# Attention, receptance and the first batch's down product in plain float32, weight splits in the first batch's slots, and another order of the lead

## The chip, the core and the metric

The kernel runs on one core of a Trainium2 chip. Its engines are TensorE (PE), VectorE (DVE), ScalarE (ACT), GpSimd (POOL) and SyncE (SP, which here only issues transfers). The metric is the device time of one run in microseconds, as the median of several runs.

## The reference, cut to what matters

There are four batches of 1,088 tokens. Each goes through linear attention with quadratic features, a channel mix with a token shift, and a gated layer that mixes over tokens.

```python
# attention: 4 heads of 32; phi(x) = outer(S1 x, S2 x), 64 features
kv = einsum('bhsf,bhsd->bhfd', phi(k), v); z = sum(phi(k), axis=2)
x = einsum('bhsf,bhfd->bhsd', phi(q), kv) / (einsum('bhsf,bhf->bhs', phi(q), z) + 1e-6)
# channel mix on x of 128 channels, x_prev is x one token earlier
xk = mu_k * x + (1 - mu_k) * x_prev;  xr = mu_r * x + (1 - mu_r) * x_prev
k = maximum(xk @ w_k, 0)                                # 1,024 wide
y = sigmoid(xr @ w_r) * ((k * k) @ w_v)
# gated layer
h = maximum(y @ w_in, 0); u, v = h[..., :512], h[..., 512:]
v_n = (v - mean(v)) / sqrt(var(v) + 1e-6)
out = (u * (w_spatial @ v_n + b_spatial)) @ w_out
```

## The kernel before, in words

**Split precision.** Most products take operands of type float32r. To keep accuracy an operand x is held as two parts, `x_hi` (x rounded by a copy) and `x_lo = x - x_hi`, and `three` (L1121) adds the three products hi.hi, lo.hi and hi.lo in one bank: three matmul instructions with a weight load each. ACT makes the hi parts (line L531 is its copy helper), DVE or POOL the lo parts. The keys' projection (`k_project`, L1143) and the features times values (`k_values`, L1157) are plain float32 matmuls already.

**Tiling.** A batch's tokens stand in three groups of 384, 384 and 320. A group of the channel mix is eight *slots*, one for each 128 of the 1,024 hidden channels, so a batch has 24 slots (`SLOTS`). In a slot PE does `up` (three matmuls), and two slots later `down` (three matmuls into bank `Dn`); between them ACT takes the relu and DVE and ACT make the square and its two parts `k2_hi` and `k2_lo` (names `k_hi`, `k_lo` in the rows). Slot 3 of a group has `receptance` on `xr`.

**Attention of the next group** is laid into the slots. For each of two pairs of heads, `q_expand` makes the two feature factors. Its input `qhl` holds hi in partitions 0 to 63 and lo in 64 to 127, so it needs two matmuls for each factor, with `sq_hi` and `sq_lo`. ACT copies one factor out, DVE multiplies (`q_features`, L882), ACT and DVE split the result (`qf_hi`, `qf_lo`), and `attend` (three matmuls) multiplies it with the split `kv`. ACT copies numerator and denominator out (`q_out`), DVE divides (L894, L897) and mixes to `xk` and `xr`, which are both split. The dict `Attention` says in which slot each step stands: in the first batch in slots 0 to 6 of a group, later in slots 0 to 7.

**Stages.** *Lead*: features of all keys, kv, and attention of the first group. *First*: the 24 slots of batch 0, no spatial mixing. *Full* (twice, in a loop): the 24 slots of batch i together with the value projection, normalisation and spatial mixing (`mix_step`, 12 units of nine steps of two or three matmuls) of batch i-1. The value projection and normalisation fill slots 0 to 11, called the *head* here; the rest of the spatial mixing fills slots 12 to 23, the *tail*. *Final*: the same for the last batch without a next one; *last*: the spatial part of the last batch.

**Weights.** In the lead ACT makes wk_hi, wv_hi and after them wr, win and wout hi; DVE makes the lo parts of wk and wv, POOL those of wr, win and wout. The spatial weights are eight slabs of 128x1088 and a last one of 64 rows. Their raw values go through eight staging slots that share memory with the normalised values. POOL issues their transfers, four at first and each other one when a slot is free; ACT makes the hi part of slabs 0 to 3 and the last, POOL copies slabs 4 to 7, and POOL makes all lo parts (`ws_lo`, L477). ACT and PE wait for all of it at the end of *first*.

**What sets the order.** Nothing is scheduled by a tool. Each engine's instructions stand in the order of its own block and wait on semaphores, so an instruction that waits holds up all that stand behind it. The banks are three that go round (`A`), two for spatial sums, and one each for out, down and attention (`Q`).

Of the kernel before, what the change touches and what calls it, by code (L numbers as in the profile page):

```python
# [5 lines left out]
F32 = mybir.dt.float32  # L30
# [4 lines left out]
D = H * HD  # L35
# [25 lines left out]
class Attention:  # L61

    def __init__(self, features, attend, take, divide, mix, mix_split, q_hi, q_lo):
# [100 lines left out]
def a_order(kind):  # L164
# [3 lines left out]
    if kind == "lead":  # L168
        o = [("kproj", 0), ("kproj", 1), ("b", -1, 0), ("b", -1, 1), ("kproj", 2)]
# [39 lines left out]
HI_POOL = [4, 5, 6, 7]  # L209
# [4 lines left out]

def wait(eng, sem, value):

    if isinstance(value, int) and value <= 0:
        return
    eng.wait_ge(sem, value)


def build(nc, qT, kT, vx, s12, x_mu, w_k, w_v, w_r, w_in, w_out, wsT, b_sp, outT):
# [25 lines left out]
    wk = [put(f"wk_{x}", [P, FF], F32R) for x in ("hi", "lo")]  # L248
    wv = [put(f"wv_{x}", [P, NFF, D], F32R) for x in ("hi", "lo")]
    win = [put(f"win_{x}", [P, FF], F32R) for x in ("hi", "lo")]  # L250
    wout = [put(f"wout_{x}", [P, NC, D], F32R) for x in ("hi", "lo")]
    wr = [put(f"wr_{x}", [P, D], F32R) for x in ("hi", "lo")]
    sq = [put(f"sq_{x}", [P, 2, P], F32R) for x in ("hi", "lo")]
    sk = put("sk", [P, 2 * H * R], F32)
    kv_hi = put("kv_hi", [P, PAIRS, P], F32R)
    kv_f, kv_lo = value_and_lo("kv", [P, PAIRS, P])
# [12 lines left out]
    stage_at = [norm_at + 4 * S * n for n in range(8)]  # L269
    assert 8 * S <= HALF * (NT + FULL)  # L270
# [4 lines left out]
    sq_f = put("sq_f", [P, 2, P], F32, at=u_at)  # L275
# [20 lines left out]
    xr_at = cursor[0]  # L296
    xr_hi = put("xr_hi", [P, GMAX], F32R)
    xr_f, xr_lo = value_and_lo("xr", [P, GMAX])
# [21 lines left out]
    def stage(name, n, shape):  # L320
        return put(name, shape, F32, at=stage_at[n])
    raw_wk = stage("raw_wk", 0, [P, FF])
    raw_wv = stage("raw_wv", 1, [P, NFF, D])
    raw_wr = stage("raw_wr", 2, [P, D])
    raw_wout = put("raw_wout", [P, NC, D], F32, at=stage_at[2] + 4 * D)
    raw_win = stage("raw_win", 3, [P, FF])
    WS_SLOT = [4, 5, 6, 7, 0, 1, 2, 3, 4]
    raw_ws = [stage(f"raw_ws{s}", WS_SLOT[s], [P, S]) for s in range(NT)]
    raw_bias = stage("raw_bias", 5, [P, S])

# [1049 lines left out]
```

## Time and profile before

| what | us |
|---|---|
| median of 3 runs (555.18 to 557.28) | 557.12 |
| span of the profiled execution | 554.9 |
| lead, 0 to the first `up` | 36.07 |
| first batch | 83.99 |
| two full batches, from 120.06 | 122.5 and 121.4 |
| final and last, from 363.96 | 191.0 |
| PE busy | 479.6 (86%) |
| DVE busy | 356.4 (64%) |
| ACT busy | 278.8 (50%) |
| POOL busy | 117.3 (21%) |

Matmuls are pipelined, so an instruction's duration contains latency; the time that a stream of them takes is read from the distance between starts (the pitch). The granted clock has two levels, 1.2 and 2.4 GHz. The view of the clock has no event before 39.48 us, so its 1.00 for the lead is no reading: there the pitch tells the level.

### The profile page before, as it was taken

Reading aid. Unit: us, or ns where it says so; the run is one execution under the profiler, and the core shown is the slowest. Engines: PE = TensorE matmul, PEld = TensorE weight load, DVE = VectorE, ACT = ScalarE, POOL = GpSimd, SP = SyncE. Lnnn points to the kernel's source line nnn. Section 1 sums busy time; section 2 is a strip of 40 time slices with the busy share of each in tenths; the row PEclk is TensorE's granted clock in tenths of the full one; section 3 lists DMA queues with packets and bytes.
Section 4 is the critical chain, followed back from the end, with each engine's and each line's share of the span. In section 5 each row is a group of like instructions: output and inputs, shape, how many; then the busy total and the mean of one; then the engine's idle time right before and its main releaser. Section 6 shows DMA issues by size and latency. Waiting matters only on the chain.

```text
span 554.9 us, 7909 instructions
## 1 busy us (share of the span) xinstructions
PE 479.6 (86%) x2640; PEld 454.8 (82%) x2640; DVE 356.4 (64%) x634; ACT 278.8 (50%) x603; POOL 117.3 (21%) x139
## 2 busy tenths in 40 slices
PE   4836668868889999988889999989599999899996
PEld 3735567757789999977879999968489999799996
DVE  6476897679984753679985643689884543684311
ACT  2357754788664333458563334378454433452211
POOL 1033892015530000005420000016410000281000
PEclk9998676879889999999899999999999999999999
DMA  9501811000020010010120100010000000000000
GB/s 258 178 24 42 246 24 30 0 24 2 28 83 1 1 44 2 15 35 0 45 65 0 28 14 0 14 36 1 1 1 0 15 1 16 12 2 0 15 15 12
DMA packets 13933, 18.48 MB, mean 33 GB/s; under 512 B 1360, under 2 KB 11984, under 8 KB 13904
## 3 DMA queue, kind: packets, MB, share of 16 engines
q1 hardware_dynamic: 12384, 13.09, 8.1%
q0 software_dynamic: 1376, 5.02, 2.7%
q8 instruction: 16, 0.26, 0.2%
q14 instruction: 13, 0.11, 0.1%
q10 hardware_dynamic: 144, 0.00, 0.0%
HBM read 15.88 MB, written 2.23 MB: 33 GB/s over the span
## 4 chain that ended last, share of the span: by engine, by line
PE 63%; DVE 18%; ACT 10%; issue 5%; POOL 1%; DMA 1%; SPq 0%; DVEq 0%; ACTq 0%
PE bank L1123 18%; PE bank L1125 17%; PE bank L1124 17%; PE bank L1157 4%; DVE k_lo L946 4%; DVE bn L970 2%; ACT k L633 2%; DVE val L980 2%; DVE den L894 2%; PE bank L1252 2%; PE bank L1253 1%; DVE qf_lo L887 1%; PE bank L1143 1%; DMA qraw<-qT 1%; DVE xk_lo L911 1%
## 5 line engine op out<-in xcount | busy, mean ns | idle before, releaser
L1123 PE MATMUL bank<-ws_hi,vn_hi 128*128 128x384 f32 (+1 forms) x384 | 127.9, 333 | 1.7 <-POOL vn_lo L511 1.2
L1125 PE MATMUL bank<-ws_hi,vn_lo 128*128 128x384 f32 (+1 forms) x384 | 126.9, 331 | 0.0
L1124 PE MATMUL bank<-ws_lo,vn_hi 128*128 128x384 f32 (+1 forms) x384 | 126.9, 330 | 0.0
L1123 PEld LDWEIGHTS bank<-ws_hi,vn_hi 128*128 128x128 f32 x384 | 72.9, 190 | 3.8 <-POOL vn_lo L511 2.1
L1124 PEld LDWEIGHTS bank<-ws_lo,vn_hi 128*128 128x128 f32 x384 | 72.9, 190 | 0.7
L1125 PEld LDWEIGHTS bank<-ws_hi,vn_lo 128*128 128x128 f32 x384 | 72.9, 190 | 0.0
L633 ACT ACTIVATE k<-bank 128x384 f32<-128x384 f32 (+1 forms) x96 | 45.0, 469 | 55.0 <-PE bank L1125 53.5
L504 POOL TENSOR_TENSOR rstd<-mv,scalars 128x1 f32<-128x1 f32 x36 | 8.2, 227 | 302.6 <-DVE mv L974 302.6
L665 ACT ACTIVATE u<-bank 128x384 f32<-128x384 f32 (+1 forms) x48 | 22.7, 473 | 84.5 <-PE bank L1125 84.4
L946 DVE TENSOR_TENSOR k_lo<-k,k_hi 128x384 fp32r<-128x384 f32 (+1 forms) x96 | 58.6, 614 | 2.4 <-ACT k L642 1.2
L531 ACT ACTIVATE gt_hi<-gt 128x384 fp32r<-128x384 f32 (+1 forms) x52 | 26.3, 506 | 52.1 <-PE bank L1125 35.4
L998 DVE TENSOR_TENSOR gt<-bank,u 128x384 f32<-128x384 f32 (+1 forms) x48 | 25.5, 530 | 39.2 <-PE bank L1253 39.2
L1123 PE MATMUL bank<-k_hi,wv_hi 128*128 128x384 f32 (+1 forms) x96 | 35.5, 370 | 16.9 <-DVE k_lo L946 11.2
L1123 PE MATMUL bank<-xk_hi,wk_hi 128*128 128x384 f32 (+1 forms) x96 | 35.3, 368 | 16.4 <-DVE xk_lo L911 16.0
L1004 DVE TENSOR_TENSOR gt_lo<-gt,gt_hi 128x384 fp32r<-128x384 f32 (+1 forms) x48 | 25.6, 533 | 36.7 <-ACT gt_hi L531 36.5
L640 ACT ACTIVATE k_hi<-k 128x384 fp32r<-128x384 f32 (+1 forms) x96 | 48.1, 501 | 1.5
L511 POOL TENSOR_TENSOR vn_lo<-val,vn_hi 128x512 fp32r<-128x512 f32 x32 | 42.7, 1335 | 5.8 <-ACT vn_hi L531 5.7
L894 DVE RECIPROCAL den<-den 128x192 f32<-128x192 f32 (+1 forms) x24 | 30.1, 1266 | 17.6 <-ACT den L621 17.6
L1123 PEld LDWEIGHTS bank<-k_hi,wv_hi 128*128 128x128 f32 x96 | 19.7, 205 | 21.2 <-DVE k_lo L946 13.4
L1123 PEld LDWEIGHTS bank<-xk_hi,wk_hi 128*128 128x128 f32 x96 | 20.1, 209 | 19.3 <-issue 17.4
L980 DVE TENSOR_SCALAR val<-val,mv,rstd 128x512 f32<-128x512 f32 x36 | 31.6, 876 | 4.4 <-POOL rstd L506 2.8
L1124 PE MATMUL bank<-xk_lo,wk_hi 128*128 128x384 f32 (+1 forms) x96 | 34.0, 354 | 0.0
(145 smaller groups left out, 1084.6 us busy)
## 6 DMA issues: line engine op xcount, KB each, us to landing
raw_ws<-wsT POOLq DMA_DIRECT2D x8, 544.0 KB, 6.2
qraw<-qT SPq DMA_DIRECT2D x16, 192.0 KB, 3.4
kraw<-kT SPq DMA_DIRECT2D x4, 544.0 KB, 4.6
vraw<-vx SPq DMA_DIRECT2D x4, 520.0 KB, 4.5
outT<-ob SPq DMA_DIRECT2D x8, 192.0 KB, 1.9
qraw<-qT SPq DMA_DIRECT2D x8, 160.0 KB, 3.0
outT<-ob SPq DMA_DIRECT2D x4, 160.0 KB, 1.8
raw_ws<-wsT POOLq DMA_DIRECT2D x2, 272.0 KB, 6.5
```

What stands on the lines that cost most here:

```text
L511: g_.tensor_tensor(vn_lo[t][:, :], value_tile(t)[:, :], vn_hi[t][:, :].bitcast(F32), ALU.subtract) \
L531: return sc.activation(dst, src, ACT.Copy)
L633: sc.activation(r[(g * NFF + j) % 3][:, 0:n], pb[:, 0:n], ACT.Relu) \
L640: last = sc.activation(k2_hi[b3][:, 0:n], r[b3][:, 0:n], ACT.Square)
L894: v_.reciprocal(den[:, cols], den[:, cols]).then_inc(sm["den_inv"], 1)
L946: v_.tensor_tensor(k2_lo[at % 3][:, 0:n], r[at % 3][:, 0:n], f32(k2_hi[at % 3][:, 0:n]), ALU.subtract) \
L980: v_.tensor_scalar(value_tile(t)[:, :], value_tile(t)[:, :], mv[:, t, 0:1], rstd[:, t:t + 1], ALU.subtract, ALU.mult).then_inc(sm["vn_set" ...
L998: v_.tensor_tensor(gt[unit % 2][:, 0:n], mix_bank(kind, unit)[:, 0:n], u[c][:, 0:n], ALU.mult) \
L1004: v_.tensor_tensor(gt_lo[unit % 2][:, 0:n], gt[unit % 2][:, 0:n], f32(gt_hi[:, 0:n]), ALU.subtract) \
L1123: mm(dst, w[0], x[0], start=start, stop=False)
L1124: mm(dst, w[0], x[1], start=False, stop=False)
L1125: return mm(dst, w[1], x[0], start=False, stop=stop)
```

## The change

It does the following.

1. `q_expand`, `attend` and `receptance` use plain float32 operands and one matmul in place of the split ones. `q_expand` reads `qraw` itself; its two products take partitions 0 to 63 and 64 to 127. All splits of q, qf, kv and xr go.
2. In batch 0 `down` is one float32 matmul with the raw `w_v`, so its square is one operation, on ACT in even slots and on DVE in odd ones. `k2_hi` and `k2_lo` are not made there.
3. The raw weights land where their lo part will be (`value_and_lo`), so no staging slots are needed. SP issues all weight transfers. ACT makes the hi parts and DVE the lo parts, between the slots of batch 0 by two tables. POOL does none of it.
4. Lead: k is loaded in three pieces, q is queued ahead of v; all three key projections stand first, then both q products; wv's split moves to slots 20 and 21. Eight matmuls on zeros stand ahead of everything on PE. The denominator is copied out before the numerator, and the reciprocal waits for it alone. ACT loads its table with a sigmoid at the start.
5. The loops over the full batches are written out, so semaphore values are constants. PE waits for each spatial slab when it first uses it.

```diff
+FIRST_SQUARES = "AD" * (UPS // 2)
+SQUARES = "".join("B" if at in (2, 4, 5, 6) else "S" for at in range(UPS))
...
+FIRST_HI = {0: "win", 1: "wout", 2: ("ws", 0), 4: ("ws", 1), 6: ("ws", 2), 8: ("ws", 3), 10: ("ws", 4),
...
+FIRST_LO = {0: "ones", 1: "win", 2: "wout", 3: ("ws", 0), 5: ("ws", 1), 7: ("ws", 2), 9: ("ws", 3), 11: ("ws", 4),
...
-    ws_lo = [put(f"ws_lo{s}", [P, S], F32R) for s in range(FULL)]
+    raw_ws, ws_lo = zip(*[value_and_lo(f"ws{s}", [P, S]) for s in range(FULL)])
...
@@ PE: q_expand, attend
-                mm(a[:, 0:n], sq[0][:, 0, :], qhl[:, p, 0:n], start=True, stop=False)
-                mm(a[:, 0:n], sq[1][:, 0, :], qhl[:, p, 0:n], start=False, stop=True)
+                mm(a[:, 0:n], sq[0:64, 0, :], qraw[0:64, p, 0:n], start=True, stop=True)
                 pb = bank(("b", g, p))
-                mm(pb[:, 0:n], sq[0][:, 1, :], qhl[:, p, 0:n], start=True, stop=False)
-                mm(pb[:, 0:n], sq[1][:, 1, :], qhl[:, p, 0:n], start=False, stop=True).then_inc(sm["a_full"], 1)
+                mm(pb[:, 0:n], sq[64:128, 1, :], qraw[64:128, p, 0:n], start=True, stop=True) \
+                    .then_inc(sm["a_full"], 1)
...
-                pe.wait_ge(sm["qf_lo_set"], PAIRS * G + p + 1)
-                to, _, hi, lo = pair_place(kind, p)
-                three(to[:, 0:n], (kv_hi[:, p, :], kv_lo[:, p, :]), (hi[:, 0:n], lo[:, 0:n]), True, True) \
-                    .then_inc(sm["nd_full"], 1)
+                pe.wait_ge(sm["qf_set"], PAIRS * G + p + 1)
+                to, f = pair_place(kind, p)
+                mm(to[:, 0:n], kv[:, p, :], f[:, 0:n], start=True, stop=True).then_inc(sm["nd_full"], 1)
@@ PE: down
+                if squares(e) == "A":
+                    pe.wait_ge(sm["k2_hi_set"], scalar_squares(e))
+                else:
+                    pe.wait_ge(sm["k2_lo_set"], vector_squares(e))
+                if squares(e) in "AD":
+                    mm(Dn[:, 0:n], raw_wv[:, j, :], r[e % 3][:, 0:n], start=j == 0, stop=j == NFF - 1) \
+                        .then_inc(sm["down_used"], 1)
@@ PE: receptance
-                three(pb[:, 0:n], (wr[0][:, :], wr[1][:, :]), (xr_hi[:, 0:n], xr_lo[:, 0:n]), True, True) \
-                    .then_inc(sm["a_full"], 1)
+                mm(pb[:, 0:n], wr[:, :], xr[:, 0:n], start=True, stop=True).then_inc(sm["a_full"], 1)
@@ PE: lead
+                pe.wait_ge(sm["warm_set"], 1)
+                for _ in range(WARM):
+                    mm(O[:, :], y_hi[:, 0:P], y_hi[:, 0:512], start=True, stop=True)
@@ ACT: slots
+                if not spatial and at in FIRST_HI:
+                    split_hi(FIRST_HI[at])
...
-            if kind == "first":
-                act.wait_ge(sm["wsp_lo"], FULL + 2)
@@ DVE: slots
+                if not spatial and at in FIRST_LO:
+                    split_lo(FIRST_LO[at])
@@ each engine
-        with pe.Fori(1, B - 1) as i:
+        for i in range(1, B - 1):
             stages(i, "full")
```

PE in the lead, from its start to the attention of the first group, before (`sk,kraw` is the keys' projection, `kp` the key features):

```order
L1143 MATMUL bank<-sk,kraw 128x64 x6
L1170 MATMUL bank<-qhl,sq_hi 128x384
L1171 MATMUL bank<-qhl,sq_lo 128x384
L1173 MATMUL bank<-qhl,sq_hi 128x384
L1174 MATMUL bank<-qhl,sq_lo 128x384
L1143 MATMUL bank<-sk,kraw 128x64 x2
L1157 MATMUL bank<-vraw,kp 128x65 x6
L1123 MATMUL bank<-qf_hi,kv_hi 128x384
L1124 MATMUL bank<-qf_lo,kv_hi 128x384
L1125 MATMUL bank<-qf_hi,kv_lo 128x384
```

The same stretch of PE now:

```order
L1204 MATMUL bank<-y_hi 128x512 x8
L1063 MATMUL bank<-sk,kraw 128x64 x8
L1063 MATMUL bank<-sk,kraw 64x64
L1090 MATMUL bank<-qraw,sq 128x384
L1092 MATMUL bank<-qraw,sq 128x384
L1077 MATMUL bank<-vraw,kp 128x65 x6
L1100 MATMUL bank<-qf,kv 128x384
```

The four matmuls of a q pair have become two and the three of an attend one, the third key projection has moved ahead of the q products, and the eight on zeros are new.

DVE in the first batch, slots 2 to 5 of the first group, before (`k_lo` is the lo part of a square, `den` the denominator):

```order
L887 TENSOR_TENSOR gt_lo<-gt_158,gt_hi 128x384
L946 TENSOR_TENSOR k_1_lo<-k_1_126,k_hi_130 128x384
L946 TENSOR_TENSOR k_2_lo<-k_2_128,k_hi_131 128x384
L894 RECIPROCAL den<-den 128x192
L946 TENSOR_TENSOR k_0_lo<-k_0_124,k_hi_129 128x384
L894 RECIPROCAL den<-den 128x192
L897 TENSOR_TENSOR xT<-xT,den 128x384
```

The same slots of DVE now:

```order
L748 TENSOR_TENSOR win_lo<-win,win_hi 128x1024
L867 TENSOR_TENSOR k_1_135<-k_1_135 128x384
L748 TENSOR_TENSOR wout_lo<-wout,wout_hi 128x512
L819 RECIPROCAL den<-den 128x192
L748 TENSOR_TENSOR ws_lo<-ws_58,ws_hi_49 128x1088
L867 TENSOR_TENSOR k_0_133<-k_0_133 128x384
L819 RECIPROCAL den<-den 128x192
L823 TENSOR_TENSOR xT<-xT,den 128x384
```

A k_lo in every slot has become a square in every second one, and the lo parts of the weights stand between.

## Rows read from the trace of the kernel before

**Rows 1.** The page's 40 slices: busy tenths, granted clock, GB/s moved.

```profile
POOL 1033892015530000005420000016410000281000
PEclk9998676879889999999899999999999999999999
GB/s 258 178 24 42 246 24 30 0 24 2 28 83 1 1 44 2 15 35 0 45 65 0 28 14 0 14 36 1 1 1 0 15 1 16 12 2 0 15 15 12
```

**Rows 2.** Windows: length; busy us (count) of PE, PEld, DVE, ACT, POOL; clock; DMA; GB/s.

```profile
0.00:36.07 36.07, 17.23 (x68) 16.05 (x69) 22.32 (x48) 12.61 (x23) 6.97 (x13) 1.00 0.55 168
36.07:120.06 83.99, 59.04 (x243) 52.98 (x244) 62.52 (x82) 57.98 (x123) 35.83 (x22) 0.76 0.21 61
242.60:286.00 43.40, 37.07 (x183) 32.95 (x183) 39.14 (x72) 31.74 (x70) 19.37 (x26) 0.96 0.12 34
286.00:364.00 78.00, 76.19 (x478) 75.44 (x478) 43.75 (x87) 31.96 (x74) 0.00 (x0) 1.00 0.06 17
364.00:409.00 45.00, 36.32 (x184) 31.34 (x184) 40.45 (x73) 32.02 (x71) 18.69 (x26) 1.00 0.04 12
409.00:461.00 52.00, 51.53 (x305) 51.21 (x306) 25.74 (x51) 20.34 (x45) 0.00 (x0) 1.00 0.01 5
461.00:555.00 94.00, 87.16 (x523) 84.56 (x521) 40.02 (x70) 28.68 (x59) 17.05 (x26) 1.00 0.03 11
```

**Rows 3.** Timeline of the lead: start, us, engine, line, operation, out<-in, count, idle before.

```profile
9.11 0.84 ACT L531 ACTIVATE qhl<-qraw 128x768 fp32r<-128x768 f32 x1 [1.73 <-DMA qraw<-qT]
...
15.07 8.13 PE L1157 MATMUL bank<-vraw,kp 128*128 128x65 f32 x36
...
28.28 2.56 DVE L894 RECIPROCAL den<-den 128x192 f32<-128x192 f32 x2 [0.56 <-ACT den L621]
...
34.38 0.96 DVE L876 TENSOR_TENSOR qhl<-qraw,qhl 64x768 fp32r<-64x768 f32 x1
...
36.53 0.52 PE L1124 MATMUL bank<-xk_lo,wk_hi 128*128 128x384 f32 x1
36.85 0.52 PE L1125 MATMUL bank<-xk_hi,wk_lo 128*128 128x384 f32 x1
```

**Rows 4.** Timeline of PE in a full batch: 22 split matmuls, then float32 ones.

```profile
174.81 0.34 PE L1124 MATMUL bank<-ws_lo,vn_hi 128*128 128x384 f32 x1
...
178.52 0.34 PE L1125 MATMUL bank<-ws_hi,vn_lo 128*128 128x384 f32 x1
...
179.22 1.45 PE L1157 MATMUL bank<-vraw,kp 128*128 128x65 f32 x12
180.47 0.42 PE L1123 MATMUL bank<-y_hi,win_hi 128*128 128x384 f32 x1
```

**Rows 5.** Timeline of PE: float32 matmuls on 128, then on 64 partitions.

```profile
193.93 1.00 PE L1157 MATMUL bank<-vraw,kp 128*128 128x65 f32 x8
...
194.86 0.66 PE L1157 MATMUL bank<-vraw,kp 64*128 64x65 f32 x4
...
195.45 0.44 PE L1123 MATMUL bank<-y_hi,win_hi 128*128 128x384 f32 x1
```

**Rows 6.** First batch: two groups of its lines; the timeline's wk_lo and a ws_lo.

```profile
L946 DVE TENSOR_TENSOR k_lo<-k,k_hi 128x384 fp32r<-128x384 f32 (+1 forms) x23 | 18.1, 802 | 1.2 <-ACT k L642 1.2
L640 ACT ACTIVATE k_hi<-k 128x384 fp32r<-128x384 f32 (+1 forms) x24 | 12.0, 501 | 0.4
...
25.36 1.22 DVE L826 TENSOR_TENSOR wk_lo<-raw_wk,wk_hi 128x1024 fp32r<-128x1024 f32 x1 [0.52 <-ACT wk_hi L531]
43.34 2.48 POOL L477 TENSOR_TENSOR ws_lo<-raw_ws,ws_hi 128x1088 fp32r<-128x1088 f32 x1 [9.86 <-ACT ws_hi L531]
```

**Rows 7.** Timeline of DVE in a full batch's head: splits that the change removes.

```profile
246.78 0.56 DVE L887 TENSOR_TENSOR qf_lo<-qf,qf_hi 128x384 fp32r<-128x384 f32 x1 [0.31 <-ACT qf_hi L531]
...
256.17 1.27 DVE L887 TENSOR_TENSOR qf_lo<-qf,qf_hi 128x384 fp32r<-128x384 f32 x1 [0.30 <-ACT qf_hi L531]
...
270.42 0.82 DVE L876 TENSOR_TENSOR qhl<-qraw,qhl 64x640 fp32r<-64x640 f32 x1
```

More of the change, by code:

```diff
@@ L212, with kind_of, r_use @@
 LO_DVE = [t for t in range(NT) if t not in LO_POOL]
+def kind_of(i):
+    return "first" if i == 0 else "full" if i < B - 1 else "final"
+def r_use(i, g):
+    return a_use(i, ("r", g), kind_of(i))[1] + 1
 def wait(eng, sem, value):
-    if isinstance(value, int) and value <= 0:
-        return
-    eng.wait_ge(sem, value)
+    if value > 0:
+        eng.wait_ge(sem, value)
 def build(nc, qT, kT, vx, s12, x_mu, w_k, w_v, w_r, w_in, w_out, wsT, b_sp, outT):
@@ L301, in build @@
                  put(f"xk1_{n}_lo", [P, GMAX], F32R, at=u_at + 4 * GMAX * (2 * n + 1))) for n in range(2)]
-    kab = put("kab", [P, 2, 3, H * R], F32, at=xr_at)
+    kab = [put(f"kab{g}", [P, 2, 3, H * R], F32) for g in range(NG)]
     qraw = put("qraw", [P, PAIRS, GMAX], F32)
-    qhl = put("qhl", [P, PAIRS, GMAX], F32R)
-    qf_hi = put("qf_hi", [P, GMAX], F32R)
-    qf, qf_lo = value_and_lo("qf", [P, GMAX])
+    qf = put("qf", [P, GMAX], F32)
     xT = put("xT", [P, 1 + GMAX], F32)
@@ L519, in _ @@
         pool.wait_ge(sm["scalars_set"], 1)
-        pool.wait_ge(sm["wsp_lo"], FULL + 2)
-        norm(0)
-        with pool.Fori(1, B) as i:
+        for i in range(B):
             norm(i)
@@ L554, in spatial_weights @@
[L554 to L566 removed]
+        act.wait_ge(sm["scalars_set"], 1)
@@ new lines, in _, with weight_hi, split_hi @@
+        sc.activation(den[:, 0:1], scalars[:, 0:1], ACT.Sigmoid)
+        def weight_hi(dst, src, loaded, value, done):
+            act.wait_ge(sm[loaded], value)
+            copy(dst, src).then_inc(sm[done], 1)
+        def split_hi(what):
+            if what == "win":
+                weight_hi(win[0][:, :], raw_win[:, :], "w_in", 16, "win_hi_set")
+            elif what == "wout":
+                weight_hi(wout[0][:, :, :], raw_wout[:, :, :], "w_out", 16, "wout_hi_set")
+            elif what == "wv":
+                weight_hi(wv[0][:, :, :], raw_wv[:, :, :], "w_v", 16, "wv_hi_set")
+            elif what == "both":
+                weight_hi(ws_both[:, :], raw_both[:, :], "w_sp8", 32, "both_hi")
+            elif what == "bias":
+                weight_hi(ws_bias[:, :], raw_bias[:, :], "w_b", 32, "bias_hi")
+            else:
+                s = what[1]
+                weight_hi(ws_hi[s][:, :], raw_ws[s][:, :], f"w_sp{s}", 16, "wsp_hi")
@@ new lines, in bias_ones, with split_lo @@
+        def bias_ones():
+            v_.memset(vn_bias[64:128, :].bitcast(F32), 0.0).then_inc(sm["cleared"], 1)
+            dve.wait_ge(sm["cleared"], 1)
+            for at in (BIAS_HI, BIAS_LO):
+                v_.memset(vn_bias[at:at + 1, :].bitcast(F32), 1.0).then_inc(sm["ones_set"], 1)
+        def split_lo(what):
+            if what == "ones":
+                bias_ones()
+            elif what == "win":
+                weight_lo(win[1][:, :], raw_win[:, :], win[0][:, :], "win_hi_set", 1, "win_lo_set")
+            elif what == "wout":
+                weight_lo(wout[1][:, :, :], raw_wout[:, :, :], wout[0][:, :, :], "wout_hi_set", 1, "wout_lo_set")
+            elif what == "wv":
+                weight_lo(wv[1][:, :, :], raw_wv[:, :, :], wv[0][:, :, :], "wv_hi_set", 1, "wv_lo_set")
+            elif what == "both":
+                weight_lo(ws_both[64:128, :], raw_both[64:128, :], ws_both[64:128, :], "both_hi", 1, "both_lo")
+            elif what == "bias":
+                weight_lo(ws_bias[96:128, :], raw_bias[96:128, :], ws_bias[96:128, :], "bias_hi", 1, "bias_lo")
+            else:
+                s = what[1]
+                weight_lo(ws_lo[s][:, :], raw_ws[s][:, :], ws_hi[s][:, :], "wsp_hi", s + 1, "wsp_lo")
@@ L1078, in stages @@
                     square_lo(at - 1)
[L1079 to L1080 removed]
                 if j == 0:
[L1082 removed]
+                    mix_r(G - 1, tok(g)[1], g)
                 if spatial and 1 <= at <= NT:
@@ L1110, in _ @@
         stages(0, "first")
-        with dve.Fori(1, B - 1) as i:
+        for i in range(1, B - 1):
             stages(i, "full")
```

485 lines of the change are left out of this document (193 added, 292 removed).

## The prediction, made before the changed kernel ran

> **What bounds the kernel now.** I read the slices first, then the windows by stage, then the waits and the timeline of the stages that were not dense. The slices show one engine that differs from the rest: POOL works hard in slices 3 to 8 and hardly later, and exactly there the granted clock falls to 6 to 8 tenths [rows 1]. The windows put numbers to it [rows 2]. The lead (0 to 36.07 us) and the first batch (36.07 to 120.06, 83.99 us) come before the first spatial mixing. In the first batch no engine is the bound by itself: PE is busy for 59.0 of 84 us at a mean clock of 0.76, DVE for 62.5, ACT for 58.0, POOL for 35.8. In a full batch two parts differ: a head of 43.4 us in which DVE is busy for 39.1 (it sets the pace, PE has gaps), and a tail of 78.0 us in which PE is busy for 76.2 at full clock (PE alone sets the pace). The final batch has the same head, 45.0 us, and a tail of 52.0 us with PE busy for 51.5; the last stage is 94.0 us, PE 87.2. So time can come out of the lead and the first batch through any engine, out of a head through DVE alone, and each nanosecond added to PE in a tail is paid in full.
>
> **Price of a plain float32 matmul.** No row has one with 384 columns, so I bound it. The feature-by-value product is float32 with 65 columns; each of its matmuls stands as two instructions. At the full level twelve take 180.47 - 179.22 = 1.25 us, 0.104 each [rows 4]; at the half level 36 take 8.13, 0.226 each [rows 3]. Since that follows the clock, it is array time: 0.104 us is 250 columns at 2.4 GHz, 0.226 is 271 at 1.2 GHz. A load of 128 and 65 moving columns are 193; with the moving columns passed twice they are 258. I read it as two passes an instruction, four a matmul. A split-precision instruction with 384 columns has a pitch of (178.52 - 174.81)/21 = 0.177 us [rows 4], and 0.32 at the half level (36.53 to 36.85) [rows 3]; three are 0.53. A float32 matmul of 384 columns is then 4 x 160 ns = 0.64 us with the weight loads hidden, 0.75 with two loads of 53 ns exposed; the low end, two instructions at the pitch of the others, is 0.35. I take 0.70, by the twelve-instruction row. So **each float32 replacement of three split matmuls costs PE +0.17 us** (-0.18 to +0.22).
>
> The two q products are float32 too, each on 64 partitions. Before, four split matmuls: 0.71 us. After, four instructions of 0.35: 1.40. Besides, they use half the array's rows. A row shows what that costs: the eight instructions on 128 rows from 193.93 would end by pitch at 194.76, the first on 64 rows starts at 194.86, and after the fourth, due to end at 195.28, the next comes at 195.45 [rows 5]: about 0.27 us for going over and back. I take 0.3, so 1.7 for the pair, +1.0 if the products run one after the other. They read different halves of the rows and write different banks, so the second may start under the first: three instruction times, 1.35, +0.64. I take **+0.8 a pair** (bounds +0.3, four instructions at 0.177 with the change-over, and +1.2 with loads exposed).
> The Trainium skill (TensorEngine Tiling (Array Packing), Key Properties) says that a change of tiling mode drains the engine, which speaks against this edit, and that different tiles can load and multiply in parallel, which speaks for it. The 0.27 us agrees with the first; no run here shows the second. By the first alone the pair is +1.0, by the second alone 1.05 - 0.71 = +0.34; the latter is part of a rival below.
>
> **Lead, 36.07 us before.** Off the path go the q splits (ACT 0.84 us at 9.11 with DVE's half behind it, which also stood ahead of the second feature product, and DVE 0.96 at 34.38, ahead of xk_lo) [rows 3], the splits of kv and of wv. Step by step after: q is queued ahead of v, so it lands some 2 us before the 9.1 at which ACT started on it, at 7.0 to 7.5; two pairs 3.2 us (6 at the half level) give 10.5 or 13.3; the 36 kv instructions 3.7 or 8.1; mask 0.7; two float32 attends 1.4 or 2.7; the last denominator copied by 1.0 later; two reciprocals 2.56 [rows 3]; multiply, mix, xk_hi, xk_lo 2.7 with no POOL beside them. That is 22.6 with the clock up and 31 with it down. The eight warm-up matmuls on zeros (8 x 0.43 at the half level, begun at about 1.5 us) are to raise the clock; but the kv row shows 8.1 us of dense float32 that left it at the half level. I take 26: **-10 us** (-5 to -13). wk's split (DVE 1.22) lies under kv. If the warm-up does nothing it costs nothing: the first third of k may land about a microsecond before it ends, but q, which the chain waits for, lands later than both.
>
> **First batch, 83.99 us before.** DVE: the 23 k_lo go (18.1 us) [rows 6], six qf_lo and three xr_lo at 0.56 [rows 7], three q splits at 0.9: -25.8, leaving 36.7. Added are 12 squares at 0.55, eight ws_lo at 1.3 (wk_lo's 1.22 [rows 6] for 1,088 columns), win, wout, wv, both halves of the last slab and the ones: 6.6 + 10.4 + 7.1 = +24. But k_lo's mean was 802 ns here where its own cost is about 0.55: 31% of it was lost while POOL was at work. POOL's ws_lo took 2.48 us each [rows 6]; after, POOL has nothing in this stage. Taking the same 31% off the 36.7 gives 25 + 24 = 49 us (61 if nothing is got back). ACT loses 12.0 us of k_hi [rows 6], half its squares (5.9) and 7 of small splits and gains 7 of weights: 40. PE at full clock: up 12.0, 24 float32 downs 15.8 (16 x 0.70 + 8 x 0.58), six pairs 9.7, attends 4.0, receptance 2.0, k products 1.9, kv 3.7: 49. So PE and DVE stand level at 49. A stage paced by one engine took 43.40/39.14 = 1.11 times that engine; the old first batch took 84/62.5 = 1.34 [rows 2]. With POOL's chain gone and two equal engines in lockstep I take 1.2: 59 us, **-25** (-8 to -29). Weights: SP now issues all of them; at the 258 GB/s of the first slice [rows 1] the 9.5 MB up to the third q chunk, the last in that queue, have landed by 37 us; it is wanted in slot 8, at about 45. A slab not yet landed would stop ACT's order; slab 7 is due at 35 and used after 60.
>
> **Full and final batches.** In a head DVE loses three qf_lo, two xr_lo and a q split (0.56, 1.27, 0.82 among the rows [rows 7]; the 1.27 met POOL, and that collision moves to the next operation): 3.6 us of own cost, and about 1.1 of waiting for qf_hi. PE there gains three pairs and three attends, partly in DVE's path: -3 (0 to -4.7). A tail of a full batch has three pairs, three attends and one receptance: 2.4 + 0.5 + 0.2 = +3.1 (-0.2 to +4.5). The final batch's tail has one of each: +1.1. Sum: 2 x (+0.1) - 1.9 = **-2** (-14 to +11). The unrolled loop: 0; the final batch, already straight code with constant waits, had a head of 45.0 against 43.4 in the loop. The last stage is unchanged.
>
> **Sum.** 554.9 - 10 - 25 - 2 = 517.9 us of span. The median of the runs, 557.1, is 2.2 above the profiled span: 520.
>
> **Rivals.** (a) Lockstep stays: DVE gets back half of its stretch (55) and the first batch keeps the ratio 1.34: 74, lead 29, batches +3: 554.9 - 7 - 10 + 3 + 2.2 = 543. For it: in the old stage waits chained PE, ACT and DVE with none full. Against: two hops a slot (k_hi, k_lo) go, and POOL's.
> (b) Slower: float32 work leaves the clock at the half level. Then the lead takes 31 and PE's 49 us become 98 in the first batch, PE-bound; the pairs cost their high end, +10: 554.9 - 5 + 14 + 10 + 2.2 = 576. It decides from the point where 49 x (1 + s) exceeds 84 + 5 - 10: a share s over 60% of the stage at the half level. The old stage had 48% (mean 0.76); kv's 8.1 us speak for it. Against: half of PE's work is still the split matmuls, and PE would be denser than before.
> (c) The q halves overlap fully and the change-over hides: a pair is 3 x 0.35 = 1.05, +0.34, batches -10, first batch 49 x 1.11 = 54, lead 23: 554.9 - 13 - 30 - 10 + 2.2 = 504. Two-row-group work is not in the trace.
>
> **How the numbers follow.** Forecast 0.69, (a) 0.13, (b) 0.06, (c) 0.12. The forecast alone spans 508 to 536; taking in about half of (a) and of (c) gives 505 to 542, with about 0.19 outside. Half a per cent, 2.8 us, is about what a measurement can tell from no change. Faster 0.92, same 0.02, slower 0.06.
>
> **What would show it.** The first up product at 24 to 28 us; the second batch's at 80 to 90; POOL empty until then; the mean clock of the first batch above 0.85; DVE operations there at 0.55 us instead of 0.80; a float32 instruction of 384 columns at a pitch of 0.32 to 0.38; tails of the full batches longer by 2 to 4 us and heads shorter by 2 to 4. Wrong if the clock stays down in the first batch, if a q pair costs over 1.2 us more, or if ACT is found waiting for a weight slab.

## The result

The changed kernel takes 534.22 us (median of 4 runs, 533.05 to 539.56) against 556.15 us before: a ratio of 0.963 (95% interval 0.957 to 0.969). The forecast was 520 with a range of 505 to 542. The sign is right and the time lies in the range, but 14 us above the point. The profiled execution spans 530.9 us, 24.0 less than before, where the sum said 37. Here and below a run more than 1.5% above the fastest of its kernel stays out of the ratio, while the median takes in every run.

### The profile page after: what moved, and what is told of

Read it like the earlier page. It is cut to its first block, busy times and chain, and to the rows that moved or that the text cites. A ratio compares the mean times of both kernels' runs of the same rounds, so it can differ in the third digit from the quotient of the medians.

```text
span 530.9 us, 6937 instructions
## 1 busy us (share of the span) xinstructions
PE 474.9 (89%) x2588; PEld 421.9 (79%) x2588; DVE 309.2 (58%) x576; ACT 242.8 (46%) x516; POOL 74.5 (14%) x111
## 3 DMA queue, kind: packets, MB, share of 16 engines
q1 hardware_dynamic: 14144, 18.66, 11.7%
## 4 chain that ended last, share of the span: by engine, by line
PE 66%; DVE 18%; ACT 7%; issue 4%; DMA 3%; SPq 1%; POOL 1%; DVEq 0%; ACTq 0%
PE bank L1041 18%; PE bank L1043 17%; PE bank L1042 17%; PE bank L1077 3%; PE bank L1090 3%; DVE den L819 3%; DVE val L911 2%; DVE k_lo L878 2%; PE bank L1100 2%; DMA kraw<-kT 2%; PE bank L1185 2%; PE bank L1124 2%; DVE bn L901 2%; PE bank L1186 2%; PE bank L1063 1%
## 5 line engine op out<-in xcount | busy, mean ns | idle before, releaser
L1041 PE MATMUL bank<-ws_hi,vn_hi 128*128 128x384 f32 (+1 forms) x384 | 130.5, 340 | 1.6 <-POOL vn_lo L483 1.2
L1041 PE MATMUL bank<-xk_hi,wk_hi 128*128 128x384 f32 (+1 forms) x96 | 41.3, 430 | 13.9 <-DVE xk_lo L845 13.9
L501 ACT ACTIVATE gt_hi<-gt 128x384 fp32r<-128x384 f32 (+1 forms) x48 | 24.2, 505 | 52.7 <-PE bank L1043 38.0
L878 DVE TENSOR_TENSOR k_lo<-k,k_hi 128x384 fp32r<-128x384 f32 (+1 forms) x72 | 43.1, 599 | 1.7
L590 ACT ACTIVATE k_hi<-k 128x384 fp32r<-128x384 f32 (+1 forms) x72 | 36.2, 503 | 1.7
L1041 PEld LDWEIGHTS bank<-xk_hi,wk_hi 128*128 128x128 f32 x96 | 18.4, 191 | 20.6 <-issue 16.3
L1043 PE MATMUL bank<-xk_hi,wk_lo 128*128 128x384 f32 (+1 forms) x96 | 32.2, 335 | 0.0
L1042 PE MATMUL bank<-xk_lo,wk_hi 128*128 128x384 f32 (+1 forms) x96 | 32.1, 334 | 0.0
L863 DVE TENSOR_TENSOR k<-k 128x384 f32<-128x384 f32 (+1 forms) x60 | 31.2, 521 | 0.0
## 6 DMA issues: line engine op xcount, KB each, us to landing
ws<-wsT SPq DMA_DIRECT2D x8, 544.0 KB, 10.8
```

The lines of the kernel that those rows point to most:

```text
L590: last = sc.activation(k2_hi[b3][:, 0:n], r[b3][:, 0:n], ACT.Square)
L863: v_.tensor_tensor(x, x, x, ALU.mult).then_inc(sm["k2_set"], 1)
L878: v_.tensor_tensor(k2_lo[e % 3][:, 0:n], r[e % 3][:, 0:n], f32(k2_hi[e % 3][:, 0:n]), ALU.subtract) \
L1041: mm(dst, w[0], x[0], start=start, stop=False)
L1042: mm(dst, w[0], x[1], start=False, stop=False)
L1043: return mm(dst, w[1], x[0], start=False, stop=stop)
```

## The profile after, stage by stage

First the page's slices, as in [rows 1]. POOL is empty up to slice 6, as forecast, and the clock of the first batch (slices 2 to 6) is at 8 to 9 tenths. But the clock has a dent at slice 10, and there and at slice 19 stand 113 and 107 GB/s where [rows 1] has 28 and 45: transfers that come in one burst. (Slices count from 0.)

```profile
POOL 0000000543000000164100000044500000470000
PEclk9898998999799999998989999999999999999999
GB/s 234 353 147 69 48 30 0 26 1 3 113 1 0 1 37 24 14 26 1 107 7 2 1 0 61 0 19 19 1 1 1 16 0 16 13 1 1 15 16 12
```

The windows by stage (columns as in [rows 2]) say how much each stage gave. Heads and tails are cut here where slot 12 begins, a little later than in [rows 2]; two rows of before with that cut come first.

```profile
242.60:288.30 45.70, 38.97 (x194) 34.86 (x195) 40.89 (x75) 33.20 (x73) 19.37 (x26) 0.96 0.16 44
288.30:364.00 75.70, 74.30 (x469) 73.53 (x467) 42.00 (x83) 30.50 (x71) 0.00 (x0) 1.00 0.03 10
```

After:

```profile
0.00:23.31 23.31, 13.12 (x74) 10.36 (x75) 12.87 (x34) 7.03 (x14) 0.80 (x7) 0.96 0.92 277
23.31:86.20 62.89, 49.67 (x212) 32.86 (x212) 46.38 (x73) 40.60 (x79) 0.00 (x0) 0.93 0.28 83
86.20:130.80 44.60, 40.73 (x190) 32.31 (x189) 36.58 (x68) 30.85 (x66) 18.83 (x26) 0.96 0.03 8
130.80:215.20 84.40, 77.27 (x463) 73.80 (x461) 37.89 (x76) 27.60 (x63) 0.00 (x0) 0.96 0.10 28
215.20:258.60 43.40, 40.08 (x189) 32.57 (x190) 36.35 (x70) 30.80 (x67) 18.96 (x26) 0.96 0.04 12
258.60:344.00 85.40, 78.10 (x464) 74.63 (x462) 37.95 (x76) 27.59 (x63) 0.00 (x0) 0.96 0.10 28
344.00:386.80 42.80, 38.88 (x189) 31.55 (x190) 37.44 (x70) 31.02 (x67) 18.89 (x26) 1.00 0.04 12
```

| stage | before | after | moved by | forecast |
|---|---|---|---|---|
| lead | 36.07 | 23.31 | -12.8 | -10 |
| first batch | 83.99 | 62.89 | -21.1 | -25 |
| three heads | 139.4 | 130.8 | -8.6 | -9 |
| two full tails | 151.3 | 169.8 | +18.5 | +6.2 |
| final tail and last | 144.1 | 144.1 | 0.0 | +1.1 |

Four lines are within 4 us of the forecast. One is not: the tails of the full batches grew by 9 us each, three times what I had summed. Slot 12, their first, took 6.4 us in both full batches before and takes 14.2 and 15.1 now. The waits of PE in that stretch have one entry of that size (us in total, times, longest):

```profile
PE bank L1063 <- DMA kraw<-kT: 5.8, 1, 5.8
```

The timeline there (start, us, engine, line, operation, out<-in, count, idle before) shows what stands ahead of that transfer:

```profile
130.73 0.49 DVE L813 TENSOR_TENSOR qf<-bank,qf 128x320 f32<-128x320 f32 x1 [0.88 <-ACT qf L501]
...
131.25 1.25 SPq L414 DMA_DIRECT2D qraw<-qT  x2
...
132.61 0.52 SPq L399 DMA_DIRECT2D kraw<-kT  x1
...
137.23 1.51 PE L1063 MATMUL bank<-sk,kraw 128*128 128x64 f32 x6 [5.76 <-DMA kraw<-kT]
...
138.97 0.52 PE L1042 MATMUL bank<-ws_lo,vn_hi 128*128 128x384 f32 x1
...
139.28 0.52 PE L1043 MATMUL bank<-ws_hi,vn_lo 128*128 128x384 f32 x1
```

The feature product on DVE ends at 131.22. Only then may SP issue the q transfer of the next batch, and only behind it the k transfer, which lands 4.6 us after its issue. PE, due at about 131.5, stands for 5.76 us and goes on at the half level (pitch 0.31 to 0.32 where the dense stretch has 0.177) until 140.9. Before, the k transfer of this batch went out at 153.36, 13.7 us ahead of slot 12:

```profile
149.41 1.29 SPq L412 DMA_DIRECT2D qraw<-qT  x2
153.36 0.36 SPq L400 DMA_DIRECT2D kraw<-kT  x1
```

The reason is in two lines of the change. Before, a q transfer waited for the split of q, an early copy (`q_lo`). Now PE's products read `qraw` itself, and the transfer waits for the feature product that DVE makes from the second of them (`qf_set`), in slot 11; and `load_kv` stands behind that `load_q` on SP, as it did before.

## Experiments

**Theory and rivals.** The theory is that this queue on SP is the miss (*queue*). Against it stands a *cover*: something else is late at the same place and would make PE wait all the same. For what is left of the miss there are the clock and DVE's order in the first batch. All ratios are to the kernel before.

| kernel | median us (runs) | ratio, 95% interval |
|---|---|---|
| k_ahead | 519.93 (518.46 to 520.80) | 0.935, 0.931 to 0.938 |
| two_q | 522.82 (518.31 to 532.07) | 0.937, 0.930 to 0.944 |
| before_late | 575.95 (575.15 to 581.69) | 1.038, 1.028 to 1.048 |
| no_warm | 538.57 (534.40 to 539.66) | 0.966, 0.961 to 0.971 |
| warm12 | 516.93 (516.42 to 518.88) | 0.928, 0.921 to 0.936 |
| q128 | 523.98 (518.40 to 529.95) | 0.932, 0.922 to 0.942 |
| all_act | 533.01 (531.12 to 534.17) | 0.959, 0.956 to 0.963 |
| all_act12 | 515.19 (514.93 to 519.83) | 0.927, 0.920 to 0.934 |
| head_f32 | 514.50 (511.48 to 515.80) | 0.924, 0.916 to 0.932 |
| fill | 513.62 (512.98 to 514.47) | 0.922, 0.916 to 0.927 |
| best | 512.85 (512.04 to 518.29) | 0.920, 0.914 to 0.925 |
| best2 | 507.53 (505.86 to 507.67) | 0.909, 0.905 to 0.914 |

### k_ahead: the k transfer ahead of the q transfer

```diff
             if lead:
+                load_kv(i + 1)
                 load_q(i + 1, 0)
-                load_kv(i + 1)
                 load_q(i + 1, 1)
```

> The changed kernel with one swap on SP: the transfers of the next batch's k and v are issued ahead of that batch's first q transfer. Theory (queue): q is now read in place, so its transfer waits for the second feature product of the slot before the k projection (DVE, 131.23 us), and k, queued behind it, lands 6 us late; PE stands still for 5.76 us in each full batch and starts again at the half level of the clock. Then slot 12 of a full batch falls from 14.2 and 15.2 us to about 6.5 and 7, the median from 534.2 to 518 (515 to 521). Rival (cover): something else is late at the same place (v, the key features on DVE, or the normalisation that the k buffer waits for); then slot 12 keeps over 10 us and the median is 526 to 532.

It measured 519.9, 14.3 us less, within the 515 to 521 expected. In the first full batch k is now issued at 123.92, in slot 9, as soon as POOL has made the lo part of a normalised value that it waits for (`vn_lo`, done at 123.83; the row is of the timeline):

```profile
123.92 0.33 SPq L399 DMA_DIRECT2D kraw<-kT  x1
```

The tails are 76.7 us each, the first of them by its window:

```profile
135.30:212.00 76.70, 75.30 (x464) 72.15 (x463) 37.95 (x76) 27.51 (x63) 0.00 (x0) 1.00 0.06 16
```

Against 84.4 and 85.4 us that is 7.7 and 8.7 us, 16.4 in all, of which the two waits themselves are 11.7 and the rest is the clock behind them. The queue was the miss in the tails; of the 16.4 us the span kept 12.6 (530.9 to 518.3), since the first batch grew by 4.5, which is the subject of fill below. By the starts of the slots about 1.1 us remains in each tail against before.

### two_q: two buffers for q, the old order of the transfers

```diff
-    qraw = put("qraw", [P, PAIRS, GMAX], F32)
+    qraws = [put(f"qraw{n}", [P, PAIRS, GMAX], F32) for n in range(2)]
...
-            wait(sp, sm["qf_set"], PAIRS * (b * NG + g))
+            wait(sp, sm["qf_set"], PAIRS * (b * NG + g - 1))
+            qraw = qraws[(b * NG + g) % 2]
...
```

> The changed kernel with two buffers for q instead of one, transfers in the old order, so the q transfer waits for the group before last and no longer holds up k behind it. Theory (queue): the same gain as with the swap, 518 (515 to 521), since only the release of the q buffer was late. Rival (order of the transfers itself, or DMA load): k still lands after 135 us in the first full batch, and the median stays above 528.

Its tails are 76.7 us as well, and k is again issued in slot 9, 33.1 us into the batch as in k_ahead. So the stall takes both, the late release of the q buffer and the place of k behind it; either edit alone undoes it. The median is 522.8, 1.8 us above the 521 expected at most, and the runs spread over 14 us. In the profiled one the lead took 29.6 us in place of 23.3; no_warm and warm12 are about that.

### before_late: the late release alone, in the old kernel

```diff
             wait(sp, sm["q_lo"], count)
+            if g == 0:
+                wait(sp, sm["qf_lo_set"], PAIRS * b * NG)
```

> The kernel before, with one wait added on SP: the first q transfer of the next batch, and with it k and v behind it, also waits for the last feature split (qf_lo) of the batch that runs, which is about when the changed kernel releases its q buffer. Theory (queue): that wait alone costs the old kernel what it costs the new one: slot 12 of the full batches grows from 6.4 us to 12 to 15 us, the median from 556.9 to 568 to 573. Rival (the stall needs something else of the change): slot 12 stays below 8 us and the median within 2 us of 556.9.

It costs the old kernel 18.7 us (575.95 against 557.23 in the same runs). Slots 12 take 15.9 and 17.3 us. In the second batch PE waits there:

```profile
PE bank L1145 <- DMA kraw<-kT: 7.5, 1, 7.5
```

So one wait on SP, without any of the rest of the change, makes a stall of this size (a little more than expected, 568 to 573).

### no_warm and warm12: the matmuls on zeros

no_warm, on the changed kernel:

```diff
-WARM = 8
+WARM = 0
```

warm12, on k_ahead:

```diff
-WARM = 8
+WARM = 12
```

> The changed kernel without the eight matmuls on zeros at the start of PE. Theory (the zeros raise the clock): the key projections, both q pairs and the 36 feature-by-value matmuls run at the half level: 36 of them take 8.1 us in place of 4.4, the q pairs 2.6 in place of 1.3, the first up product comes at 27 to 30 us in place of 23.3, the median is 538 to 541. Rival (the projections raise it by themselves): the first up product by 24.5 us and the median within 1 us of 534.2.

> The changed kernel with the k transfer ahead of q and twelve matmuls on zeros in place of eight. Eight raised the clock in the profiles of three kernels and not in that of the kernel with two q buffers, whose first up product then came at 29.6 us in place of 23.3. Theory (eight are at the edge): with twelve the first up product comes by 24 us and all runs lie within 517 to 520.5, median 518.5; the four more take 1.7 us of PE before q has landed, so they cost under 1 us. Rival (it is not the number): the runs spread by over 4 us again, or the median rises above 521.

In the changed kernel's profile the key projections run at the full level right behind the zeros, the halves of a q pair start together, and the 36 instructions of the feature-by-value products take about half of the 8.13 us of [rows 3]:

```profile
1.31 3.57 PE L1204 MATMUL bank<-y_hi 128*128 128x512 f32 x8 [1.31 <-POOL y_hi L468]
...
4.72 2.22 PE L1063 MATMUL bank<-sk,kraw 128*128 128x64 f32 x18
...
7.46 0.56 PE L1090 MATMUL bank<-qraw,sq 64*128 64x384 f32 x1 [0.51 <-DMA qraw<-qT]
...
7.46 0.59 PE L1092 MATMUL bank<-qraw,sq 64*128 64x384 f32 x1
...
10.11 4.37 PE L1077 MATMUL bank<-vraw,kp 128*128 128x65 f32 x36 [1.09 <-DMA vraw<-vx]
...
23.31 0.66 PE L1041 MATMUL bank<-xk_hi,wk_hi 128*128 128x384 f32 x1 [6.49 <-DVE xk_lo L845]
```

In no_warm the 36 take 8.13 us and the first up product comes at 28.9. The same happened in two_q, behind the same eight zeros:

```profile
4.89 3.92 PE L1064 MATMUL bank<-sk,kraw 128*128 128x64 f32 x18
...
11.60 8.13 PE L1078 MATMUL bank<-vraw,kp 128*128 128x65 f32 x36
```

In head_f32, below, the key projections took 3.92 us too; there the clock rose at 10.9 us, in time for the 36, and the first up product came at 24.5.

So the lead is 5.6 us shorter where the clock is up by the 36 (23.3 against 28.9; the medians differ by 4.4, with overlapping intervals of the ratio). Of the six profiles with eight zeros the key projections ran at the full level in four, and the 36 in five. With twelve the first up product came at 23.7, no earlier than with eight where eight work. The runs lie within 2.5 us of each other, as k_ahead's do, and the median is 516.9, 3.0 below k_ahead and lower than I expected, but the intervals of the two ratios overlap. All five profiles with twelve have the 36 at the full level; against five of six with eight, that shows no difference. The Trainium skill (TensorE: Matmul & The Clock Gate, What's actually happening) says that the number of matmuls at the low level at a kernel's start differs from run to run; the rows agree, as far as kernels with the same start on PE can show it.

### q128: the two q products one after the other on 128 partitions

```diff
-                mm(a[:, 0:n], sq[0:64, 0, :], qraw[0:64, p, 0:n], start=True, stop=True)
+                mm(a[:, 0:n], sq[:, 0, :], qraw[:, p, 0:n], start=True, stop=True)
```

and the same for the second, on top of k_ahead.

> The changed kernel with the k transfer ahead of q, and each q product on all 128 partitions (the other half of its weights is zero), so the two products of a pair run one after the other, with no change to 64 rows. Theory (the halves run side by side): a pair goes from about 0.94 us with its change-over to 1.28 (four instructions of 0.32); PE sets the pace in the tails, seven pairs there and some of the other seventeen are paid: median from 519.9 to 522 to 526. Rival (the change to 64 rows costs what the overlap gains): within 1.5 us of 519.9.

The times don't decide: the five runs go from 518.4 to 530.0, the two shortest (518.4 and 519.0) are no longer than k_ahead's, and the interval of the ratio takes in all of k_ahead's. The two profiles do, for the stages behind the first batch: from the second batch on it is 430.5 us here against 427.5, +3.0. A pair in the tail of k_ahead, then one here, each from the last spatial matmul to the second matmul behind the pair:

```profile
309.61 0.30 PE L1186 MATMUL bank<-ws_bias,vn_bias 97*128 97x320 f32 x1
309.84 0.59 PE L1090 MATMUL bank<-qraw,sq 64*128 64x384 f32 x1
309.85 0.59 PE L1092 MATMUL bank<-qraw,sq 64*128 64x384 f32 x1
310.27 0.48 PE L1090 MATMUL bank<-qraw,sq 64*128 64x384 f32 x1
310.27 0.48 PE L1092 MATMUL bank<-qraw,sq 64*128 64x384 f32 x1
310.69 0.41 PE L1041 MATMUL bank<-k_hi,wv_hi 128*128 128x320 f32 x1
310.94 0.31 PE L1042 MATMUL bank<-k_lo,wv_hi 128*128 128x320 f32 x1
```

```profile
312.26 0.31 PE L1186 MATMUL bank<-ws_bias,vn_bias 97*128 97x320 f32 x1
312.41 0.81 PE L1090 MATMUL bank<-qraw,sq 128*128 128x384 f32 x2
313.06 0.81 PE L1092 MATMUL bank<-qraw,sq 128*128 128x384 f32 x2
313.41 0.60 PE L1041 MATMUL bank<-k_hi,wv_hi 128*128 128x320 f32 x1
313.85 0.31 PE L1042 MATMUL bank<-k_lo,wv_hi 128*128 128x320 f32 x1
```

Less the pitches of the two ordinary 320-column matmuls (0.147 each) a pair is 310.94 - 309.61 - 0.29 = 1.04 us on two row halves, 313.85 - 312.26 - 0.29 = 1.30 on all rows, and 0.71 split, before. The halves run at the same time. The 1.04 is two steps of 0.42 us and 0.20 around them. In the lead of the changed kernel, where halves follow halves without a change, the later steps are 0.32 (8.18 to 8.50), so my estimate is 0.64 for the products and 0.40 for the change-over there and back. The Trainium skill (TensorEngine Tiling (Array Packing), Key Properties) has both rules, the drain and the tiles side by side; the rows show the second to outweigh the first, by 0.26 us a pair.

### all_act and all_act12: no squares on DVE in the first batch

```diff
-FIRST_SQUARES = "AD" * (UPS // 2)
+FIRST_SQUARES = "A" * UPS
```

all_act on the changed kernel, all_act12 on warm12.

> The changed kernel with all 24 squares of the first batch on ACT, none on DVE. Theory (DVE's order): in the first batch PE waits 9.8 us, in four places, for squares that stand on DVE behind a weight split or a reciprocal; on ACT they follow the relu at once, so the first batch falls from 62.9 to 54 to 57 us and the median to 526 to 528. Rival (level load): ACT, busy for 40.6 us, gets 6 more and its relus come later; the stage stays at 61 to 65 us and the median within 2 us of 534.2.

> The kernel with k ahead of q and twelve zero matmuls, with all squares of the first batch on ACT. With eight zero matmuls and the old order of k this moved the first batch from 62.9 to 61.4 us and the median by 1.2 us, less than its runs can tell. Theory (level load): PE's waits for squares on DVE (8.5 us in the kernel with twelve zero matmuls) become waits for xk_lo and ACT, and the median stays within 1.5 us of 516.9. Rival (DVE's order is part of the miss): the first batch is shorter by 3 us or more and the median 512 to 514.5.

PE's waits in the first batch, with those of the changed kernel first:

```profile
PE bank L1041 <- DVE xk_lo L845: 6.5, 1, 6.5
PE bank L1124 <- DVE k L867: 9.8, 4, 3.6
```

and of all_act:

```profile
PE bank L1041 <- DVE xk_lo L845: 11.6, 3, 6.5
PE bank L1124 <- ACT k L588: 2.1, 4, 0.9
```

(6.5 us of each xk_lo entry lie ahead of the first up product.) The 9.8 us for squares are gone, 7 came back as waits for xk_lo and for squares on ACT, and the stage fell by 1.5 us. My expectation of all_act was wrong. That the engines are level, so that the order decides which of them is late, fits these waits but is not shown by them alone. all_act12 moved the median by 1.7 us, which the runs can't tell from nothing; its first batch is 4.8 us shorter in the profile, but 4.4 of that are two slots at the full clock (6.4 us) that warm12 ran at the half level (10.8), which is the subject of fill.

### head_f32: float32 down products in the heads too

```diff
-SQUARES = "".join("B" if at in (2, 4, 5, 6) else "S" for at in range(UPS))
+SQUARES = "A" * 12 + "S" * 12
```

with memory of its own for the raw w_v, which the heads now read, and PE's wait for w_v's lo part 12 slots later, on top of k_ahead.

> The changed kernel with the k transfer ahead of q, and with the float32 down product and one square on ACT also in slots 0 to 11 of the three later batches. It takes 12 splits and eight squares, some 11 us, off DVE in each head and adds 12 x 0.11 us to PE. Theory (DVE still sets the pace of a head): each head falls from 42.7 to 39 to 41 us, the median from 519.9 to 511 to 516. Rival (PE sets it by now): heads of 42.5 to 44.5 us and a median of 519 to 524.

The second full batch's head, of k_ahead and then of head_f32:

```profile
212.00:254.70 42.70, 38.83 (x189) 31.47 (x190) 37.32 (x70) 30.98 (x67) 18.89 (x26) 1.00 0.14 39
```

```profile
209.00:249.20 40.20, 39.18 (x179) 30.07 (x180) 26.67 (x51) 29.34 (x63) 17.38 (x26) 1.00 0.14 41
```

DVE loses 10.7 us and the head 2.5, down to 1.0 us above PE's busy time. The heads were still held by DVE, but taking 10.7 us off it gave no more than 2.5. The median is 514.5, within the expectation of *DVE sets the pace*.

### fill: matmuls for nobody where PE stood idle

```diff
+                for _ in range(FILL):
+                    mm(O[:, :], raw_wv[:, 0, :], raw_wv[:, 0:4, :], start=True, stop=True)
...
+                if kind == "first" and KV_SLOT.get((g, j)) == 0:
+                    for _ in range(2):
+                        mm(O[:, :], raw_wv[:, 0, :], raw_wv[:, 0:4, :], start=True, stop=True)
```

on top of warm12, with FILL = 6. The first stands at the end of the lead, the second ahead of `k_values(0)`.

> The kernel with k ahead of q and twelve zero matmuls, plus float32 matmuls whose sums nobody reads, in two places where PE stands idle: six between the first group's attend and its first up product (PE waits 6.5 us there for DVE's reciprocals and mix), two ahead of the first feature-by-value product of the first batch (PE waits 1.6 us there for the key features). In the kernel with k ahead of q the clock is at the half level after each of these waits: until 27.7 us, and from 58.7 to 67 us, where three slots take 10.8 us. Theory (idle PE loses the clock, and that is the miss in the first batch): with both filled the clock stays up, the slots after the second place take 6.4 us in place of 10.8, the first batch falls from 65.5 to 58 to 61 us and the median from 516.9 to 510 to 513. Rival (the clock falls for another reason, or the lost time comes back as waits): first batch over 63.5 us and a median of 515.5 to 519.

In k_ahead PE waits 1.64 us for the key features (timeline), and in the window behind it the clock is 0.50:

```profile
58.87 1.66 PE L1077 MATMUL bank<-vraw,kp 128*128 128x65 f32 x12 [1.64 <-DVE kp L794]
```

```profile
60.30:66.50 6.20, 6.20 (x25) 5.36 (x25) 3.03 (x4) 2.53 (x6) 0.00 (x0) 0.50 0.01 3
```

In fill the wait is covered, and the window behind it is at 1.00:

```profile
54.79 1.88 PE L1276 MATMUL bank<-raw_wv 128*128 128x512 f32 x4
56.60 1.52 PE L1078 MATMUL bank<-vraw,kp 128*128 128x65 f32 x12
```

```profile
57.90:66.50 8.60, 8.41 (x52) 6.39 (x51) 7.25 (x14) 4.28 (x10) 0.00 (x0) 1.00 0.01 2
```

The two slots behind it (three in my expectation) take 6.4 us in place of warm12's 10.8, the first batch 60.7 in place of 65.5, and the median falls from 516.9 to 513.6, 0.6 us short of the expectation. The first place gave little: the first seven slots are 2.4 us shorter (13.0 against 15.4), but by slot 9 only 0.4 us of it is left, the rest went into waits. That the wait is what loses the clock is not settled by this: k_ahead, warm12, q128, head_f32 and best all lost it behind a wait of 1.5 to 1.6 us, and the four that waited 0.4 to 1.4 us there (all_act, all_act12, the changed kernel, no_warm) kept it, but two_q waited 1.6 us at the same place and kept it too.

### best and best2: what held, together

best is warm12 with head_f32's edit, best2 has fill's as well.

> The three edits that held, together: k ahead of q, twelve zero matmuls, float32 down products and ACT squares in slots 0 to 11 of the later batches. If they add: 516.9 - (519.9 - 514.5) = 511.5, with heads of 40.2 to 42 us and all runs within 3 us. If the spread of the head kernel (511.5 to 515.8) came from the start of the clock, all runs lie below 513; if it came from the heads, it is there again.

> All that held: k ahead of q, twelve zero matmuls, the float32 matmuls in the two places where PE stood idle, and float32 down products with ACT squares in slots 0 to 11 of the later batches. If the parts add: 513.6 - (516.9 - 512.9) = 509.6 us, first batch 60 to 61 us, heads 42, 40.2 and 40.2 (507 to 511). If the first batch's clock falls in spite of the filling, its slots after the feature-by-value products take over 10 us again and the median is 513 to 516.

best gave 512.9 with one run at 518.3. In the profiled run (515.8) the first batch still lost the clock and took 68.1 us. best2 gave 507.5 and runs within 1.8 us, a little below the sum of its parts: first batch 60.6, heads 42.0, 40.2 and 40.3. It is 5.0% below the changed kernel and 9.1% below the kernel before.

## Why the prediction was right in sign and short in size

**The step that missed** is one that the working doesn't have. The part on the weights follows what SP now issues, and nothing says what SP now waits for. `load_q`'s wait moved from the copy of q (slot 7) to the feature product made from it (slot 11), four slots later, and the k transfer stands behind it. k_ahead prices it at 16.4 us of the two tails, before_late shows that it needs nothing else. With it taken away the span is 518.3 us against 517.9 of the sum, but two misses cancel in that: k_ahead's first batch is 67.4 us, 8 longer than forecast, and its lead and its three tails are 8 shorter.

**Price of float32: a term mis-sized, on the safe side.** An instruction of 384 columns has a pitch of 0.32 at the full level (two take 313.06 - 312.41 = 0.65 in q128's rows), within the 0.32 to 0.38 named. The matmul is 0.64 and in the tails the replacement of three split ones is +0.11, not +0.17. The pair is +0.33 to +0.35 (1.04 to 1.05 against 0.70 to 0.71), not +0.8: the number of rival (c), +0.34, was right to 0.01 us, but partly by luck: it has three instruction times of 0.35 and a hidden change-over, where the rows show two of 0.32 and a change-over of about 0.40 (q128). The row that I leaned on, [rows 5], prices the change-over (0.27) but not the overlap. A full tail from slot 12 has two pairs (the third, in slot 11, counts with the head here), three attends and a receptance: 2 x 0.35 + 4 x 0.11 = 1.1, and k_ahead's tails measured about +1.1 each.

**Lead: right in its two ends.** My working had 22.6 with the clock up and 31 with it down; the two are 23.3 and 28.9 to 29.6. I took 26 because the kv row stayed at the half level in [rows 3]; what decides is whether the clock is up by then. -12.8 in place of -10. Inside the 22.6 two terms were off and nearly cancel: the two q pairs took 1.5 us where 3.2 stands, and PE then waited 1.1 us for v; the 36 took 4.4, not 3.7.

**First batch: the term for the ratio.** The busy times came close: DVE 46.4 (49 forecast), PE 49.7 at a clock of 0.93 (49 at full), DVE's squares and ws_lo at 0.55 and 1.3 us as taken, with POOL empty (group, busy us, mean ns, idle before):

```profile
L748 DVE TENSOR_TENSOR ws_lo<-ws,ws_hi 128x1088 fp32r<-128x1088 f32 x8 | 10.1, 1268 | 0.0
L867 DVE TENSOR_TENSOR k<-k 128x384 f32<-128x384 f32 x8 | 4.4, 549 | 0.0
```

No run takes the parts of the change in this stage singly, so how the 21 us saved divide among POOL's leaving, the float32 down product and the clock (0.76 to 0.93) is argued from these times, not shown. The stage is 62.9, not 59. That is 1.36 times DVE, where the old stage had 1.34 and I took 1.2: rival (a)'s ratio with the forecast's DVE time. all_act shows one reason why it did not fall: of 9.8 us of waits taken from one engine 7 are found again at others. How the 3.9 us divide between such waits and the clock is open: in the changed kernel itself the two slots that fill repairs ran at the full level (6.4 us), so that loss belongs to five of the kernels with k ahead and not to this miss.

**Heads: as forecast,** -2.3, -2.3 and -4.0 against -3 each. head_f32 shows that the reason, DVE, was right and nearly used up.

**Rivals.** (a) came at 62.9 only in its ratio. (b) is refuted for the stage as a whole (clock 0.93), but some stretches are at the half level. (c) had the overlap of the halves and the lead right but not the hidden change-over, and its 504 needed a first batch of 54 that no run has (60.6 at the least, in best2).

**Slips in the working.** None moves a term by much. [rows 1] has the clock at 6 to 8 tenths in slices 3 to 8, but POOL is busy for 8 and 9 tenths only in slices 4 and 5, for 2, 0 and 1 in slices 6 to 8 and for 5, 5 and 3 behind them: the two do not go together as the first paragraph says. By its own parts the low end of a tail is +0.2, not -0.2, and the high end of a pair +1.1, not +1.2. The 802 ns of k_lo mix two widths; by width they are 878 and 629 ns, against 556 and 488 in a tail, so 33% and not 31% was lost.

## What to carry to other kernels

When an operand is read in place and no longer from a copy, its buffer is released later: follow the transfer that waits for that release, and every transfer queued behind it, to whoever needs them. Price it before the arithmetic: here one wait on SP cost 16 us, and the whole error in the price of float32 was worth 4 in the two tails. Where two engines are about equally busy, a wait taken from one can come back at the other: 7 of 9.8 us did here.

## What the runs showed of the hardware

- Two float32 matmuls on different 64-row halves, into different banks, start within 0.01 us of each other, at a pitch of 0.32 us in the lead and 0.42 beside a change to or from all rows: in dense work a pair of products takes 1.04 us, change-over included, against 1.30 on all rows.
- The same eight matmuls on zeros left the next matmuls at the full level in four kernels' profiles (18 instructions of key projections in 2.22 us in the changed kernel) and at the half level in two (3.92 us in two_q and head_f32).
- Dense float32 work need not raise the clock: in two_q the 36 instructions behind them still ran at the half level (8.13 us).
- A wait of PE of 1.5 to 1.6 us stood ahead of two slots at or near the half level (10.5 to 10.8 us in place of 6.4) in five kernels; the same wait in two_q did not, nor did waits of 0.4 to 1.4 us in four others. What tells them apart stays open.
